# Attention, experts and MLP in one kernel: weight places, fill order, gates, first transfers and two small softmax operations moved

### What does this kernel compute?

```python
# q, k, v: (2, 8, 768, 64) f32; x below: (2, 768, 512)
def _attn_ref(q, k, v, n_global, n_local):            # n_global 8, n_local 96
    ...
    is_global = pos[None, :] < int(n_global)
    is_local = (rel >= 0) & (rel < int(n_local))
    keep = is_global | is_local
    dist = np.where(is_global & ~is_local, float(n_local), np.abs(rel).astype(np.float32))
    scores = scale * np.matmul(q, k.transpose(0, 1, 3, 2)) - slopes[:, None, None] * dist
    scores = np.where(keep, scores, -1000000000.0)
    a = np.exp(scores - np.max(scores, axis=-1, keepdims=True))
    a = a / (np.sum(a, axis=-1, keepdims=True) + 1e-09)
    return np.matmul(a, v)

def _moe_ref(x, w_gate, wq, wk, wv, wo):              # 4 experts of width 64, 2 of them per token
    logits = x @ w_gate
    topk = np.argpartition(-logits, K, axis=-1)[..., :K]
    ...                                               # w: softmax of the two logits
    for e in range(E):
        scores = scale * ((x @ wq[e]) @ (x @ wk[e]).transpose(0, 2, 1))
        ...                                           # causal mask, softmax -> a
        ye = a @ (x @ wv[e]) @ wo[e]
        for kk in range(K):
            out += (topk[:, :, kk] == e)[..., None] * w[:, :, kk:kk + 1] * ye
    return out

def _moe2_ref(x, U, V, w_ch1, w_ch2):                 # U 768x32, V 32x768, w_ch1 512x2048, w_ch2 2048x512
    h = x.transpose(0, 2, 1) @ U @ V
    u = x + h.transpose(0, 2, 1)
    return u + np.maximum(u @ w_ch1, 0.0) @ w_ch2
```

### What does the change do?

- Raw second halves of `wq` and `wk`, and raw `wo`, get places of their own (in `nat` and `o32`, which are empty then) and are loaded during the attention stage with the other weights; `w1` follows into `wraw` as soon as the first weights are split there.
- The first half of `wq` is split by ScalarE and VectorE at the end of the attention stage, and no longer by GpSimd behind it.
- `wo` is transposed between the two stages, through `ps_t`, and no longer in two fills behind units 1 and 2. The order in which the value projections use their banks is changed with it.
- Two of the products with `w1` stand behind units 9 and 10, ahead of the projections of the last pair; the other fills move accordingly. GpSimd splits each `w1` piece in two halves behind two units, and three places in `xh`/`xl` and two in `wqk` are shared in another order.
- The addition of epsilon to ScalarE's sums moves from GpSimd to VectorE, beside the inverse that it feeds.
- VectorE takes the first value tiles and the first expert scores alternately, and then computes the gates; the gates of batch 1 are spread over units 7 and 8. ScalarE and not VectorE copies the low part of the projected keys out of `ps_fill`.
- The counts come first on SP's queue, the queries and keys of the first two units are loaded by themselves, and the first scores wait for those alone.

The diff, cut to its core:

```diff
--- before.py
+++ after.py
...
-W1S = 5
-FILL = [(-1, 1, "p", (1, "k")), (-1, 1, "p", (1, "q")), (0, 1, "p", (1, "rest")), (1, 0, "t", 0), (1, 1, "t", 1),
-        (2, 0, "v", NT), (2, 1, "v", NT + 1), (3, 1, "v", NT + 2), (4, 0, "v", NT + 3), (4, 1, "v", NT + 4),
-        (5, 1, "v", NT + 5), (6, 0, "p", (2, "k")),
-        (6, 1, "p", (2, "q")), (7, 1, "p", (2, "rest")), (12, 0, "p", (3, "k")), (12, 1, "p", (3, "q")),
-        (13, 0, "p", (3, "rest")), (13, 1, "n", 0), (14, 0, "n", 1), (14, 1, "n", 2), (15, 1, "r", 0), (16, 1, "m", 0),
-        (17, 1, "m", 1), (18, 0, "m", 2), (18, 1, "w", 0), (19, 1, "w", 1), (20, 1, "w", 2), (22, 1, "n", 3)]
+W1_PLACE = (0, 1, 2, 0, 1, 3, 4, 2)
+FILL = [(-1, 1, "p", (1, "k")), (-1, 1, "p", (1, "q")), (0, 1, "p", (1, "rest")), (1, 1, "v", NT), (2, 1, "v", NT + 1),
+        (3, 1, "v", NT + 2), (4, 0, "v", NT + 3), (4, 1, "v", NT + 4), (5, 1, "v", NT + 5), (6, 0, "p", (2, "k")),
+        (6, 1, "p", (2, "q")), (7, 1, "p", (2, "rest")), (9, 1, "w", 0), (10, 1, "w", 1), (11, 1, "p", (3, "k")),
+        (12, 1, "p", (3, "q")), (13, 1, "p", (3, "rest")), (14, 1, "n", 0), (15, 1, "n", 1), (16, 1, "n", 2),
+        (17, 1, "r", 0), (18, 1, "m", 0), (19, 1, "m", 1), (20, 1, "m", 2), (22, 0, "w", 2), (23, 0, "n", 3)]
 W1_IN_FILL = 3
-GATES_1_AT = 8
-W1_BEHIND = {4: 0, 7: 1, 10: 2, 15: 3, 17: 4, 20: 5, 21: 6, 22: 7}
+GATES_1_AT = (7, 8)
+W1_BEHIND = {3: [(0, 0)], 4: [(0, 1)], 5: [(1, 0)], 6: [(1, 1)], 11: [(2, 0)], 12: [(2, 1)], 13: [(3, 0)], 14: [(3, 1)],
+             15: [(4, 0)], 16: [(4, 1)], 17: [(5, 0)], 18: [(5, 1)], 19: [(6, 0)], 20: [(6, 1)], 23: [(7, 0), (7, 1)]}
 VMIX_BEHIND = 2
-WO_BEHIND = {0: (12, 13), 1: (14, 15), VMIX_BEHIND: (16,)}
-WK_0, WQ_0, WV, WQK_1, WO, VMIX = 2, 4, 8, 12, 16, 17
...
+WK_0, WV, WQK_1, WO, VMIX = 2, 6, 10, 14, 15
...
-        ps_v = [ps_t[:, 0, :], ps_t[:, 1, :], ps_o[:, 0:512], ps_o[:, 512:1024]]
+        ps_v = [ps_o[:, 0:512], ps_o[:, 512:1024], ps_t[:, 0, :], ps_t[:, 1, :]]
+        v_place = (0, 1, 2, 3, 0, 2)
...
+        qk_raw = nat[:, 0:KT, :]
+        wo_raw = o32[:, 1, :, 0:DM]
...
+            sp.dma_start(cnt64[:, 0:2], t["n_local"].bitcast(I32).partition_broadcast(P)).then_inc(counts_in, 16)
             sp.dma_start(rel[:, 0:3 * P], t["rel"][:, 0:3 * P]).then_inc(dist_in, 16)
-            sp.dma_start(cnt64[:, 0:2], t["n_local"].bitcast(I32).partition_broadcast(P)).then_inc(counts_in, 16)
             sp.dma_start(kpos[:, 0:3 * P], t["kpos"][:, 0:3 * P]).then_inc(dist_in, 16)
...
+            def load_late_weights():
+                load_qk("wq", qk_first, P, 0, wq_in)
+                load_wv()
+                load_qk("wk", qk_raw, 0, 1, wqk_in)
+                load_qk("wq", qk_raw, P, 1, wqk_in)
+                sp.dma_start(wo_raw, t["wo"]).then_inc(wo_in, 16)
...
             load_keys(0)
-            load_qk("wk", 0, 0, wk_in)
             sp.dma_start(ident[:, :], t["ident"]).then_inc(ident_in, 16)
+            load_qk("wk", qk_first, 0, 0, wk_in)
             load_values(0)
...
-                    elif p == 5:
-                        load_wv()
+                        load_late_weights()
             with sp.Else():
...
-            sp.wait_ge(wl_done, WQ_0)
-            load_qk("wk", 0, 1, wqk_in)
-            load_qk("wq", P, 1, wqk_in)
-            sp.wait_ge(wl_done, WV)
-            sp.dma_start(wraw[:, 1, 0:EP * DM].rearrange("p (c n) -> p c n", c=EP), t["wo"]).then_inc(wo_in, 16)
             def load_w1(j):
                 if j == 0:
-                    sp.wait_ge(wl_done, WQK_1)
+                    sp.wait_ge(wl_done, WK_0)
+                    sp.wait_ge(wq_lo, 1)
                 elif j == 1:
-                    sp.wait_ge(fill_done, fill_of("t", 1) + 1)
-                    sp.wait_ge(wl_done, WO)
+                    sp.wait_ge(wl_done, WV)
                 else:
-                    sp.wait_ge(w1l_done, j - 1)
+                    sp.wait_ge(w1l_done, 2 * (j - 1))
...
-            def safe(d):
-                four = slice(4 * d, 4 * d + 4)
-                pool.wait_ge(exp_done, 4 * d + 4)
-                pool.tensor_scalar(seps[:, four], ssum[:, four], EPS, None, ALU.add).then_inc(safe_done, 1)
...
-                pool.wait_ge(mexp_done, 2 * v + 2)
-                pool.tensor_scalar(seps[:, col:col + 2], ssum[:, col:col + 2], EPS, None, ALU.add).then_inc(msafe_done, 1)
...
+            def split_w1(j, half):
+                if half == 0:
+                    pool.wait_ge(w1_in[j % 2], 16 * (j // 2 + 1))
+                    place = W1_PLACE[j]
+                    if place in W1_PLACE[:j]:
+                        pool.wait_ge(fill_done, fill_of("w", W1_PLACE.index(place)) + 1)
+                    else:
+                        pool.wait_ge(fill_done, fill_of("p", (1 if place < 3 else 3, "rest")) + 1)
+                k = slice(2 * half, 2 * half + 2)
+                raw, hi, lo = (x[:, k, :, :] for x in (w1_raw(j), by_unit(w1h[W1_PLACE[j]]), by_unit(w1l[W1_PLACE[j]])))
+                pool.tensor_copy(hi, raw).then_inc(w1h_done, 1)
+                pool.wait_ge(w1h_done, 2 * j + half + 1)
+                lo_of(raw, hi, lo).then_inc(w1l_done, 1)
             for v in range(M_UNIT):
                 m_scale(v)
                 for n in WO_BEHIND.get(v, ()):
                     split_weight(n)
-                if v in W1_BEHIND:
-                    split_w1(W1_BEHIND[v])
+                for j, half in W1_BEHIND.get(v, ()):
+                    split_w1(j, half)
...
-            act.dma_start(qT[:, 0, :], t["q"][0, 0]).then_inc(qk_in[0], 16)
-            act.dma_start(kT[:, 0, 0:2 * P], t["k"][0, 0, :, 0:2 * P]).then_inc(qk_in[0], 16)
+            act.dma_start(qT[:, 0, 0:2 * P], t["q"][0, 0, :, 0:2 * P]).then_inc(first_in, 16)
+            act.dma_start(kT[:, 0, 0:2 * P], t["k"][0, 0, :, 0:2 * P]).then_inc(first_in, 16)
+            act.dma_start(qT[:, 0, 2 * P:S], t["q"][0, 0, :, 2 * P:S]).then_inc(qk_in[0], 16)
...
+            def split_wq_hi():
+                act.wait_ge(wq_in, 16)
+                act.activation(wqk_h[:, :, 0:P], wq_raw, ACT.Copy).then_inc(wq_hi, 1)
...
+                    elif kind == "p" and x[1] == "k":
                         act.wait_ge(fill_done, n + 1)
-                        act.activation(woT_h[:, 2 * x:2 * x + 2, :], ps_fill.rearrange("p (c n) -> p c n", c=2),
-                                       ACT.Copy).then_inc(woT_hi, 1)
+                        act.activation(mk[:, x[0], LO], ps_fill, ACT.Copy).then_inc(k_out, 1)
...
+            for n in range(2):
+                act.wait_ge(woT_done, n + 1)
+                act.activation(woT_h[:, 2 * n:2 * n + 2, :], ps_t[:, n, :].rearrange("p (c n) -> p c n", c=2),
+                               ACT.Copy).then_inc(woT_hi, 1)
...
+            fill_hi(-1, 1)
             for v in range(M_UNIT + 2):
                 if v >= 2 and (v - 2) % 3 == 2:
                     o_out(v - 2)
-                fill_hi(v - 1, 1)
-                if v < M_UNIT:
-                    mevac(v)
+                if v:
+                    fill_hi(v - 1, 1)
+                if v < M_UNIT and v + AHEAD >= M_UNIT:
+                    mevac(v, slice(0, 2))
+                    fill_hi(v, 0)
...
+            def safe(d):
+                four = slice(4 * d, 4 * d + 4)
+                dve.wait_ge(exp_done, 4 * d + 4)
+                dve.tensor_scalar(seps[:, four], ssum[:, four], EPS, None, ALU.add).then_inc(safe_done, 1)
...
+            def safe_unit(v):
+                two = slice(2 * N_UNIT + 2 * v, 2 * N_UNIT + 2 * v + 2)
+                dve.wait_ge(mexp_done, 2 * v + 2)
+                dve.tensor_scalar(seps[:, two], ssum[:, two], EPS, None, ALU.add).then_inc(msafe_done, 1)
...
+            def split_wq_lo():
+                dve.wait_ge(wq_hi, 1)
+                dve.tensor_tensor(wqk_l[:, :, 0:P], wq_raw, wqk_h[:, :, 0:P].bitcast(F32), ALU.subtract).then_inc(wq_lo, 1)
...
+                    if d < N_DUO:
+                        attend(4 * d + 2)
+                    if 1 <= d <= N_DUO:
+                        safe(d - 1)
+                    if d < N_DUO:
+                        attend(4 * d + 3)
                     if 1 <= d <= N_DUO:
                         inverse(d - 1)
-                    if d < N_DUO:
-                        attend(4 * d + 2)
-                        attend(4 * d + 3)
...
+                    if kind == "p" and x[1] == "k":
+                        continue
...
+            take_values((0, 1))
+            m_attend(0)
+            m_attend(1)
+            take_values((2, 3))
+            m_attend(2)
+            take_values((4, 5))
+            order_experts(0)
             gates(0)
+            safe_unit(0)
             inverse_unit(0)
+            safe_unit(1)
+            inverse_unit(1)
             fill_take(-1, 1)
-            inverse_unit(1)
             for v in range(M_UNIT + 1):
                 if v:
                     fill_take(v - 1, 1)
                 if v + 2 < M_UNIT:
```

(113 more changed lines are left out.)

64 lines of the change are left out of this document (22 added, 42 removed).

### What does the profiler show before the change?

The page is one execution under the profiler, slowest core; times in us unless marked ns, Lnnn a source line. Parts: engine busy times, 40 slices in busy tenths (PEclk is TensorE's granted clock), DMA queues, the critical chain, the costliest instruction groups (busy, mean ns, idle before and its releaser), DMA issues.

```text
span 489.5 us, 8467 instructions
## 1 busy us (share of the span) xinstructions
PE 454.3 (93%) x3192; PEld 374.9 (77%) x3192; DVE 186.5 (38%) x569; ACT 166.3 (34%) x448; POOL 183.8 (38%) x278
## 2 busy tenths in 40 slices
PE   1899999897699979899899999999999999999997
PEld 1677777775487757668799888888887888888886
DVE  3788987253433543444216022222113022212212
ACT  1988886121454453465523011111112011111012
POOL 1777777906545442646703022222222022222210
PEclk9999999999899979899999999999999999999999
DMA  6989840210111010111011011111111022211103
GB/s 208 270 216 254 239 143 1 88 45 0 44 46 44 1 43 1 44 44 45 1 44 43 22 44 43 44 43 44 32 37 41 23 82 65 82 56 40 43 1 129
DMA packets 29961, 33.48 MB, mean 68 GB/s; under 512 B 9472, under 2 KB 19584, under 8 KB 29920
## 3 DMA queue, kind: packets, MB, share of 16 engines
q1 hardware_dynamic: 29488, 32.40, 22.9%
q10 hardware_dynamic: 432, 0.53, 0.3%
HBM read 29.77 MB, written 3.15 MB: 67 GB/s over the span
## 4 chain that ended last, share of the span: by engine, by line
PE 78%; POOL 6%; DVE 6%; issue 5%; ACT 3%; DMA 1%; SPq 1%; DVEq 0%; POOLq 0%; ACTq 0%
PE ps_s L1149 25%; PE ps_o L1149 21%; PE ps_t L1149 12%; PE ps_t L1401 3%; PE ps_o L1418 3%; PE ps_s L1385 3%; PE ps_o L1197 3%; PE ps_t L1177 3%; PE ps_s L1164 3%; ACT prob L598 2%; DVE prob L812 2%; POOL prob L537 1%; DMA kT<-in_k 1%; POOL prob L565 1%; PE ps_o L1328 1%
## 5 line engine op out<-in xcount | busy, mean ns | idle before, releaser
L481 POOL TENSOR_TENSOR fl<-fraw,fh 128x512 fp32r<-128x512 f32 x32 | 41.5, 1296 | 187.3 <-DVE fh L1093 187.3
L598 ACT ACTIVATE prob<-prob,smin 128x256 f32<-128x256 f32 (+3 forms) x144 | 77.7, 541 | 47.9 <-DVE smin L812 47.1
L767 ACT ACTIVATE hidh<-ps_o 128x768 fp32r<-128x768 f32 x32 | 26.0, 812 | 183.3 <-PE ps_o L1149 183.3
L1132 DVE SCALAR_TENSOR_TENSOR hidl<-ps_o,hidh 128x768 fp32r<-128x768 f32 x32 | 30.7, 958 | 94.7 <-ACT hidh L767 94.7
L537 POOL TENSOR_SCALAR prob<-prob,sinv,one 128x256 f32<-128x256 f32 (+1 forms) x96 | 50.9, 545 | 14.5 <-DVE sinv L837 14.5
L1149 PE MATMUL ps_s<-hidh,fh 128*128 128x512 f32 x128 | 50.9, 398 | 0.0
L1149 PE MATMUL ps_s<-hidh,fl 128*128 128x512 f32 x128 | 50.7, 396 | 0.0
L1149 PE MATMUL ps_s<-hidl,fh 128*128 128x512 f32 x128 | 50.3, 393 | 0.0
L565 POOL TENSOR_SCALAR prob<-prob,sinv,gate 128x128 f32<-128x128 f32 (+5 forms) x48 | 34.1, 720 | 35.2 <-DVE sinv L851 35.2
L1149 PE MATMUL ps_o<-xh,w_late 128*128 128x512 f32 (+1 forms) x160 | 42.9, 339 | 0.0
L1093 DVE CAST fh<-fraw 128x512 fp32r<-128x512 f32 x32 | 14.4, 449 | 72.7 <-PE ps_t L1149 72.7
(11 more groups left out here) (174 smaller groups left out, 986.7 us busy)
## 6 DMA issues: line engine op xcount, KB each, us to landing
fraw<-in_w SPq DMA_DIRECT2D x32, 256.0 KB, 2.7
wraw<-in_w SPq DMA_DIRECT2D x8, 512.0 KB, 3.2
kT<-in_k SPq DMA_DIRECT2D x16, 224.0 KB, 4.1
vN<-in_v SPq DMA_DIRECT2D x8, 384.0 KB, 4.8
out<-prob SPq DMA_DIRECT2D x12, 256.0 KB, 2.7
qT<-in_q SPq DMA_DIRECT2D x7, 384.0 KB, 3.2
vB<-in_v SPq DMA_DIRECT2D x8, 192.0 KB, 4.8
kT<-in_k SPq DMA_DIRECT2D x7, 128.0 KB, 3.7
```

The lines of the kernel that those rows point to most:

```text
L481: return pool.tensor_tensor(lo, raw, hi.bitcast(F32), ALU.subtract)
L598: act.activation(prob_s, prob_s, ACT.Exp, bias=smin[:, col:col + 1], scale=-1.0, accum_out=ssum[:, col:col + 1]).then_inc(done, 1)
L767: act.activation(hidh[:, f % 2, :], ps_o[:, 0:S], ACT.Relu).then_inc(hidh_done, 1)
L1132: dve.scalar_tensor_tensor(hidl[:, f % 2, :], ps_o[:, 0:S], 0.0, hidh[:, f % 2, :].bitcast(F32), ALU.max, ALU.subtract).then_inc(hidl_done, 1)
```

### How long did it take before?

| | before |
|---|---|
| median of 3 runs | 489.29 us (489.08 to 491.78) |
| the profiled execution: its own time, its span | 491.36 us, 489.5 us |
| TensorE busy, share of the span | 454.3 us, 93% |
| VectorE / ScalarE / GpSimd busy | 186.5 / 166.3 / 183.8 us |
| TensorE clock granted, mean | 0.986 of full speed |
| chain that ended last, by engine | PE 78%, POOL 6%, DVE 6%, issue 5%, ACT 3%, DMA 1% |

### What was predicted before the run?

The prediction took TensorE to bound the kernel, busy for 454 of 489.5 us. It summed 489.3 - 0.5 (start) - 12 (expert-stage pauses and clock) = 476.8 us, range 470 to 485.

### Faster or slower?

New time over old: 0.962, so faster.

The changed kernel takes 471.69 us (median, 470.58 to 474.05) against 490.53 us in the runs beside it: ratio 0.962, 95% interval 0.9587 to 0.9653. That is 18.8 us less. The forecast was 476.8 us in a range of 470 to 485.

What follows compares the result with a forecast made beforehand.

Steps and rivals of the forecast that it cites:

- TensorE is the bound, and only pauses up to 245 us and the clock behind them can be won: Whole kernel: TensorE busy 454 of 489.5 us; only its idle time up to 245 us and lost clock can be won.
- The additions of epsilon on VectorE are short and worth nothing: Both softmax stages: the additions that move to VectorE are short and were given nothing in the sum.
- 14.9 us of pauses and 5.1 us of clock are at stake: Expert stage: TensorE's listed idle times total 14.9 us; clock of 0.83 in 170-190 and 200-210 costs about 5.1 us more.
- Of these 20 us about 60% comes, 12 us: Expert stage: about 12 us won; the score-to-scaled-probability chain stays as long and some waits come back in other units.
- The start gives 0.5 us: Kernel start: smaller first transfers make scores early but not the bias; only about 0.5 us from having counts first.
- The transposes of `wo` in the shared bank make most of the pause of 5.5 us: Expert stage, 120 to 130 us: GpSimd's splits and these transposes hold up two units, 5.5 us idle.
- The gates in one piece: Expert stage: 1.1 + 1.7 us idle in 105-115 with VectorE in the gates; 3.2 us around batch 1's gates, 170-190.
- Halved `w1` splits: Expert stage: TensorE idles 1.8 us (200-210) and 1.6 us (230-245) beside whole `w1` splits; halving aims at this.
- The strongest way to the other side: Additions delay VectorE in all 24 duos, thinner fills behind units 14-21 starve TensorE: about 494 us; slower by over 1%: 0.05.

### Why was the prediction right, and where its size was off?

The main cause of the outcome: in the expert stage TensorE hardly stands idle any more behind work of other engines. Its idle time there falls from 15.8 to 2.7 us, and as the granted clock rises from a mean of 0.95 to 1.00, the same matmuls take 7.3 us less. The stage is 20.4 us shorter, and the profiled execution as a whole 19.8 us, since the attention stage ends 0.4 us later and the rest takes 243.5 us for 243.3 us; the medians differ by 18.8 us.

The forecast was 476.8 us in a range of 470 to 485. The measured 471.69 us lies in it, 1.7 us from its fast end. The mechanism was right and the size low, for one reason above all: a term put at nothing was worth 4.2 us.

- **TensorE is the bound, and only pauses up to 245 us and the clock behind them can be won.** Right. The matmuls stayed, and the whole gain was idle time and clock.
- **The additions of epsilon on VectorE are short and worth nothing.** Wrong. With the addition put back on GpSimd the changed kernel took 475.89 us, 4.2 us more. The cost was not the 0.22 us of the operation but its place: it stood behind GpSimd's splits, and VectorE, which works its list in order, waited for it at the inverse (17.5 us in the stage before, 1.8 us after) with mask steps ready behind. In the old kernel the same move alone gave 1.4 us at most (490.23 for 491.61 us, ratio 0.998, 0.996 to 1.0001), because the pauses at the gates grew by 1.2 and 0.5 us while the one at `wo` shrank by 1.1 us.
- **14.9 us of pauses and 5.1 us of clock are at stake.** Nearly right. The whole stage had 15.8 us of idle time, and the clock cost about 7.3 us, above all because 120 to 140 us, at 0.94 and 0.89, was left out of the sum.
- **Of these 20 us about 60% comes, 12 us.** Too low: of 15.8 us idle 13.1 came, and all of the clock, 20.4 of about 23 us or 88%. Without the move of the addition the kernel took 475.89 us, 14.6 us less than before, which is 63% of 23 us and within 1 us of the forecast. So the 60% would have been near the mark for the rest of the change, though no run shows that it is right for the reason given, waits that come back in other units.
- **The start gives 0.5 us.** Not seen. The first scores ran 0.9 us earlier, but VectorE's first mask step only 0.3 us (11.57 for 11.86 us). TensorE was through with the attention stage at 96.4 to 97.4 us in seven profiled kernels with the new start and at 96.9 to 97.7 us in four with the old one, so a gain of 0.5 us is within the spread.
- **The transposes of `wo` in the shared bank make most of the pause of 5.5 us.** Right, and the largest single part: with them back in two fills the kernel took 478.36 us, 6.7 us more, with a wait of 2.9 us for the bank and a clock of 0.50 from 125 to 131 us behind it. 1.0 us of the 6.7 is a wait at the first value projection that the kernel before did not have.
- **The gates in one piece.** Half right. With order, key copies and gates put back the kernel took 475.51 us, 3.8 us more. The pauses at the first gates came back (1.1 + 2.2 us idle). Those at the second did not: in one piece, but with GpSimd's splits elsewhere and a product of `wo` and `w1` beside them for TensorE, they cost 0.7 us and no clock. Of their old pause of 3.2 us, 2.1 us came from a subtraction of 2.39 us on GpSimd, beside which VectorE's first comparison took 2.34 us instead of 0.25 us: with that subtraction moved, the pause was 1.06 us.
- **Halved `w1` splits.** No worth: with whole pieces in the new order 471.8 us, the same. The order has the worth: with the fills, places and pieces of before 475.83 us, 4.1 us more.

The four parts put back singly (fills and splits, epsilon, `wo`, gates) cost 4.1 + 4.2 + 6.7 + 3.8 = 18.8 us, as much as the whole gain, and with all four back the kernel is at the time of before. That does not make them independent, and that the sum fits to the tenth is luck. Epsilon alone gave 1.4 us of its 4.2 in the old kernel, and moving only the split that disturbed the second gates made the old kernel 2.7 us slower, though it removed 2.1 us of that pause, because the epsilon addition then stood behind the split and VectorE waited 5.4 us for it. The sum of single removals from the new kernel is not what single steps from the old one would have brought.

The strongest way to the other side did not occur in either half. With the additions on VectorE the value projections began at 98.49 us, with them back on GpSimd at 98.44 us, so the attention stage was not delayed. And the thin fills behind units 14 to 21 did not leave TensorE waiting at the low clock: the clock stayed at 1.00, and of 170 to 227 us only 2.0 us were idle.

### What carries over to other kernels?

Ask of each short operation on a helper engine what stands ahead of it in that engine's list, and what stands behind the engine that waits for it; a 0.2 us step behind a 3 us item can stop two engines. When several such waits lie close together, moving one may only shift the pause, so count the pauses of a whole stage and their clock together, and test a part both by taking it out of the new kernel and by adding it to the old one. Look for a tiny operation with a long duration, and for what runs beside it: here it was GpSimd's subtraction.

### What did the runs show of the hardware?

- A small VectorE operation was held for nearly the whole length of a GpSimd operation that ran beside it. In the kernel before, the 128x96 comparison took 2.34 us beside a subtraction of 2.39 us, and 0.25 us when that was moved away. With epsilon alone moved, another gate step (128x24) took 2.32 us, from 172.75 to 175.07, beside GpSimd's 172.69 to 175.03; a 128x24 step takes 0.18 us otherwise. Both pairs ended within 0.11 us of each other. The Trainium skill, "SBUF — State Buffer", section "SBUF: two separate sides", says that the port pair VectorE and GpSimd share is an exclusive lock: a VectorE operation with two SBUF inputs contends for it with a GpSimd operation that reads SBUF, and whichever starts second is blocked until the first is done. These rows, where both inputs of the VectorE step lie in SBUF, agree.
- The moved addition can be held too. Of its 24 in the expert stage after the change nine took 0.38 to 0.85 us, where the median is 0.17 us. The longest ended with GpSimd's subtraction:

```profile
165.79 1.28 POOL L492 TENSOR_TENSOR xl<-wraw,xh 128x512 fp32r<-128x512 f32 x1
...
166.24 0.85 DVE L881 TENSOR_SCALAR seps<-ssum 128x2 f32<-128x2 f32 x1
```

- A mask step, which reads PSUM and SBUF, was not held. After the change one of 128x256 took 0.42 us from 134.10 us, inside GpSimd's subtraction of 1.30 us from 133.54 us, and one of the same size took 0.42 us with GpSimd idle in the kernel before (107.76 us).
- The same short pauses are not always followed by the same clock. With the gates put back, waits of 1.1 and 2.2 us at the first gates left it at 1.00 in 115 to 120 us; with epsilon alone moved in the old kernel, waits of the same lengths were followed by 0.50 from 116 to 119 us, the lower of the two levels (1.2 GHz), and so by 0.66 in 115 to 120. Even one pause in one place differs: behind the wait of about 3.1 us at the second gates, 170 to 180 us had a clock of 0.66 in the kernel before and 0.83 with only the `w1` piece of unit 7 moved. A single wait of 2.9 us was followed by 0.50 from 125 to 131 us.
